# Attention scores computed turned, on 64x32 tiles of TensorE, in a fused attention and expert kernel

## What was changed

The states are laid out with the depth of a head on 64 partitions, two heads (h and h+4) one above the other. Each of the eight heads then has its own 64x32 tile of TensorE, whose product is that head's turned scores (32 x 512). ScalarE copies the turned scores to SBUF, TensorE transposes them, and ScalarE copies the scores of rows back in two halves. The column maxima are taken from the copy, the row maxima in halves. GpSimd scatters two chunks before the division and two behind it. x is loaded in pairs h, h+4, all behind `sread_made`; one layout of the gate weights is dropped, and the next batch's transposes wait for `rows_copied` where they waited for `col_exp`.

```diff
-            def scores(s, j):
-                wide = pairs_wide(j)
-                states = stT[:, :, :, :].rearrange("p q i n -> p (q i) n")
-                for c in range(CH):
-                    at = c * HN + j * 2 * NS
-                    last = nc.tensor.matmul(pA[:, at:at + wide * 2 * NS], xT[:, j, c * P:(c + 1) * P],
...
+            def score(s):
+                for k in range(2):
+                    pe.wait_ge(xT_copied[k], 2 * s + 2)
+                for j in range(PAIRS):
+                    for g in range(2):
+                        own = slice(g * D, (g + 1) * D)
+                        last = nc.tensor.matmul(bank(g)[NS * j:NS * (j + 1), :], stT[own, j, s, :], xT[own, j, :],
+                                                start=True, stop=True)
+                last.then_inc(score_made, 1)
...
+            def turn_scores(s, par):
+                pe.wait_ge(score_copied, 2 * s + 2)
+                for c in range(CH):
+                    for g in range(2):
+                        at = c * HN + g * P
+                        last = nc.tensor.transpose(pA[:, at:at + P], prob2T[par][:, g, c * P:(c + 1) * P], ident[:, :])
+                    if c % 2 == 1:
+                        last.then_inc(scores_turned, 1)
...
             def copy_scores(s, par):
                 act.wait_ge(score_made, s + 1)
-                nc.scalar.copy(prob[par][:, :, :], pA[:, :].rearrange("p (c n) -> p c n", c=CH)
-                               ).then_inc(score_copied, 1)
+                for g in range(2):
+                    nc.scalar.copy(prob2T[par][:, g, :], bank(g)).then_inc(score_copied, 1)
+
+            def copy_rows(s, par):
+                for half in range(2):
+                    act.wait_ge(scores_turned, 2 * s + half + 1)
+                    nc.scalar.copy(prob[par][:, 2 * half:2 * half + 2, :], bank(half).rearrange("p (c n) -> p c n", n=HN)
+                                   ).then_inc(rows_copied, 1)
...
             def exp_columns(s, par):
-                act.wait_ge(colmax_done, s + 1)
+                act.wait_ge(colmax_done, 2 * s + 2)
+                act.wait_ge(scores_turned, 2 * s + 2)
                 for g in range(2):
-                    last = nc.scalar.activation(prob2T[par][:, g, :], pA[:, g * NB:(g + 1) * NB], ACT.Exp,
+                    last = nc.scalar.activation(prob2T[par][:, g, :], prob2T[par][:, g, :], ACT.Exp,
...
             def softmax(s, par, reuse=None):
                 copy_scores(s, par)
                 copy_pT(s - 1)
+                copy_rows(s, par)
                 exp_columns(s, par)
...
-            def maxima(s, par):
-                dve.wait_ge(score_copied, s + 1)
-                nc.vector.tensor_reduce(rowmax[par][:, :], by_rows(par), AX.X, ALU.max).then_inc(rowmax_done, 1)
-                dve.wait_ge(scoreT_made, s + 1)
-                nc.vector.tensor_reduce(colmax[par][:, :], pA[:, :].rearrange("p (g s) -> p g s", g=2), AX.X,
-                                        ALU.max, negate=True).then_inc(colmax_done, 1)
+            def column_maxima(s, par):
+                for g in range(2):
+                    dve.wait_ge(score_copied, 2 * s + g + 1)
+                    nc.vector.tensor_reduce(colmax[par][:, g:g + 1], prob2T[par][:, g, :], AX.X, ALU.max, negate=True
+                                            ).then_inc(colmax_done, 1)
+
+            def row_maxima(s, par):
+                for half in range(2):
+                    dve.wait_ge(rows_copied, 2 * s + half + 1)
...
-                choose(r, par, 2 * s + 2)
+                choose(r, par, bank(7), between=lambda: copy_x(3, PAIRS * s + 4))
                 copy_slots(b)
-                maxima(s, par)
+                column_maxima(s, par)
+                dve.wait_ge(batch_ranked, r + 1)
+                find(r, par, CH, ROUTE * r + 6, ranks(CH))
+                row_maxima(s, par)
                 copy_turned_slots(b)
-                find(r, par, CH, ROUTE * r + 6, ranks(CH))
...
             def step(b, par, scattering=True):
                 shift(b, par)
                 if scattering:
-                    scatter(b - 2, par)
+                    scatter(b - 2, par, chunks=range(2))
                 divide(b, par)
+                if scattering:
+                    scatter(b - 2, par, chunks=range(2, CH))
...
             def load_x_next(b, par):
 
-                sp.wait_ge(x_half_used, b - 1)
-                load_x(sp, b, par, 0)
                 sp.wait_ge(sread_made, b - 1)
-                load_x(sp, b, par, 1)
+                for half in range(2):
+                    load_x(sp, b, par, half)
...
-                pe.wait_ge(col_exp, s)
+                pe.wait_ge(rows_copied, 2 * s)
                 for j in range(2):
                     transpose_x(j, par)
...
-                score(s, 2 * s + 1, 2 * s + 2)
+                score(s)
                 pe.wait_ge(prob_done, b + 1)
                 pe.wait_ge(xread_copied[1], 2 * r + 2)
+                pe.wait_ge(tally_done, r + 2)
                 turn_p(other)
                 pe.wait_ge(s_copied, b + 1)
                 pe.wait_ge(onehot_done, r + 1)
                 pe.wait_ge(tally_done, r + 1)
-                rank_rows(ranks(CH), par, CH, par)
-                pe.wait_ge(score_copied, s + 1)
-                turn_scores(par)
+                rank_rows(ranks(CH), par, CH, par).then_inc(batch_ranked, 1)
+                turn_scores(s, par)
                 pe.wait_ge(pT_copied, b + 1)
-                pe.wait_ge(tally_done, r + 2)
                 read_rows(b, 0)
+                pe.wait_ge(slots_found, r + 1)
                 turn_slots(b)
                 read_rows(b, 1)
                 pe.wait_ge(sread_copied, b + 1)
-                pe.wait_ge(slots_found, r + 1)
                 read_rows(b, 2)
```

More of the change, by code:

```diff
@@ L114, in build @@
         prob = [sb(early, f"prob{i}", [P, CH, HN]) for i in range(2)]
-        stT = sb(early, "stT", [P, 2, B * PAIRS // 2, 2 * NS])
+        stT = sb(early, "stT", [P, HALF, B, NS])
         p2 = sb(early, "p2", [P, CH, HN])
@@ L130, in build @@
         st_diag = sb(early, "st_diag", [P, B, 2 * GW])
-        gate_w = sb(early, "gate_w", [P, KD, 2, E])
         gate_by_half = sb(early, "gate_by_half", [P, KD, 2, E])
@@ L186, in build @@
         xin_loaded = [[sem(f"xin_loaded{i}_{k}") for k in range(2)] for i in range(2)]
-        x_half_used = sem("x_half_used")
         diag_zeroed = sem("diag_zeroed")
@@ L191, in build @@
         state_loaded = [sem(f"state_loaded{i}") for i in range(2)]
-        gate_loaded = sem("gate_loaded")
         consts_base = sem("consts_base")
@@ L202, in build @@
         score_copied = sem("score_copied")
-        scoreT_made = sem("scoreT_made")
+        scores_turned = sem("scores_turned")
+        rows_copied = sem("rows_copied")
         rowmax_done = sem("rowmax_done")
@@ L237, in build @@
         onehot_done = sem("onehot_done")
+        batch_ranked = sem("batch_ranked")
         ranks_made = sem("ranks_made")
@@ L335, in build, with turned_states @@
         SLOT_LOGITS = bank(1)[:, 0:ST * G8]
+        def turned_states(q, start, end):
+            return area[2 + q][:, :].rearrange("p (j m) -> p j m", j=2)[:, :, start * NS:end * NS].rearrange(
+                "p j (b n) -> p j b n", n=NS)
         HIDDEN = (bank(4), bank(5))
@@ L371, in build @@
         FIRST = 2
-        FIRST_PAIRS = (0, 2, 1, 3)
         def load_states(engine, g, start, end):
@@ L380, in load_states, with beside @@
                                  state[start:end, g * HALF + h].rearrange("b n d -> n b d")).then_inc(state_loaded[1 if start else 0], 16)
+        def beside(h):
+            return h % HALF * 2 + h // HALF
         def load_first_x(engine, half):
             for h in range(half * HALF, (half + 1) * HALF):
-                engine.dma_start(xin[0][:, :, h, :], x[0, h].rearrange("(p c) d -> p c d", c=CH)
-                                 ).then_inc(first_pair_loaded[h // 2], 16)
+                engine.dma_start(xin[0][:, :, beside(h), :], x[0, h].rearrange("(p c) d -> p c d", c=CH)
+                                 ).then_inc(first_pair_loaded[h % HALF], 16)
         def store_slots(engine, a, half):
@@ L393, in load_x @@
         def load_x(engine, b, par, half):
-            for h in range(half * HALF, (half + 1) * HALF):
-                engine.dma_start(xin[par][:, :, h, :],
+            for h in (2 * half, 2 * half + HALF, 2 * half + 1, 2 * half + 1 + HALF):
+                engine.dma_start(xin[par][:, :, beside(h), :],
                                  x[bass.ds(b, 1), h].rearrange("o (p c) d -> p (o c) d", c=CH)
@@ L404, in _ @@
             for n, w in enumerate((w_gate, w_ogate)):
-                sp.dma_start(gate_w[:, :, n, :], w.rearrange("(k p) e -> p k e", p=P)).then_inc(gate_loaded, 16)
+                for g in range(2):
+                    sp.dma_start(gate_by_half[g * D:(g + 1) * D, :, n, :],
```

(125 more changed lines are left out.)

1 line of the change is left out of this document (removed).

## The program it belongs to

```python
# B, H, S, Ns, D = 8, 8, 512, 32, 64
scores = scale * np.matmul(x, state.transpose(0, 1, 3, 2))      # rows: softmax over the 32 states
a = softmax(scores);   xread = np.matmul(a, state)
scores2 = scale * np.matmul(state, x.transpose(0, 1, 3, 2))     # the same scores, turned: softmax over 512
a2 = softmax(scores2); sread = np.matmul(a2, x)
attn = np.concatenate([xread, sread], axis=2)                   # 4352 rows of 512 after heads are merged
# then: each row goes to the expert of its largest gate logit (8 experts, 512 -> 1024 -> 512, relu),
# weighted by gate and output gate; then a dense layer 512 -> 2048 -> 512 with a piecewise quadratic between
```

## Where the time went without the edit

| | |
|---|---|
| median of three runs | 1306.15 us (1304.75 to 1306.26) |
| the profiled execution's span | 1303.3 us |
| busy share of the span: TensorE, VectorE, ScalarE, GpSimd | 99%, 73%, 31%, 29% |
| chain that ended last, TensorE's share | 94% |
| first score matmul of batches 0 to 7 starts at | 11.42, 23.01, 38.10, 52.30, 67.55, 81.74, 95.94, 110.14 us |
| granted TensorE clock | full in all 16 stretches of 10 us from 0 to 160 us |

### Profiler output for the unedited kernel

The page is one execution under the profiler, slowest core; times in us unless marked ns, Lnnn a source line. Parts: engine busy times, 40 slices in busy tenths (PEclk is TensorE's granted clock), DMA queues, the critical chain, the costliest instruction groups (busy, mean ns, idle before and its releaser), DMA issues.

```text
span 1303.3 us, 20787 instructions
## 1 busy us (share of the span) xinstructions
PE 1287.9 (99%) x6645; PEld 1067.0 (82%) x6646; DVE 951.7 (73%) x2036; ACT 409.0 (31%) x641; POOL 383.7 (29%) x212
## 2 busy tenths in 40 slices
PE   8998999999999999999999999999999999999998
PEld 6887888888888888888888888888888888888887
DVE  4777898999989889857677576675775766757444
ACT  3565333222223322422322222222222222222232
POOL 2487483596663659250000100100001001000010
PEclk9999999999999999999999999999999999999999
DMA  7976363766572747330010000100100001000000
GB/s 177 275 219 175 116 191 107 175 171 167 142 197 72 202 135 215 129 113 17 25 41 17 34 17 17 40 16 14 36 19 37 16 16 40 16 8 33 1 33 17
DMA packets 105675, 113.61 MB, mean 87 GB/s; under 512 B 50321, under 2 KB 69777, under 8 KB 105105
## 3 DMA queue, kind: packets, MB, share of 16 engines
q1 hardware_dynamic: 64016, 64.60, 18.6%
q10 hardware_dynamic: 35136, 30.42, 8.7%
q0 software_dynamic: 6464, 17.86, 3.7%
HBM read 69.83 MB, written 43.02 MB: 87 GB/s over the span
## 4 chain that ended last, share of the span: by engine, by line
PE 94%; DVE 2%; ACT 1%; SPq 1%; DMA 1%; issue 0%; ACTq 0%; POOL 0%; DVEq 0%
PE area L1885 28%; PE area L1899 28%; PE area L1834 16%; PE area L1789 16%; PE area L1565 2%; PE area L1585 1%; SPq L395 1%; PE area L1595 1%; DVE colmax L1092 1%; PE area L1552 0%; ACT prob L718 0%; DVE rowmax L1090 0%; PE area L1607 0%; ACT p L714 0%; DMA st_diag<-in_state 0%
## 5 line engine op out<-in xcount | busy, mean ns | idle before, releaser
L1885 PE MATMUL area<-ys,W 128*128 128x512 f32 (+1 forms) x1728 | 394.2, 377 | 0.0
L1899 PE MATMUL area<-W,gs 128*128 128x512 f32 x1632 | 393.5, 389 | 0.0
L1885 PEld LDWEIGHTS area<-ys,W 128*128 128x128 f32 x1728 | 313.3, 188 | 61.1
L1899 PEld LDWEIGHTS area<-W,gs 128*128 128x128 f32 x1632 | 305.3, 188 | 62.9 <-DVE gs L1447 0.2
L1348 DVE STREAM_TRANSPOSE area<-hrow 32x256 f32<-32x256 f32 x576 | 262.7, 456 | 38.9 <-ACT hrow L804 30.3
L879 ACT ACTIVATE gate<-gate,half_col 128x512 f32<-128x512 f32 (+1 forms) x144 | 100.8, 700 | 376.3 <-DVE gate L1437 374.6
L1437 DVE TENSOR_SCALAR gate<-area 128x512 f32<-128x512 f32 (+1 forms) x144 | 95.3, 662 | 159.1 <-PE area L1885 159.0
L1834 PE MATMUL area<-W,hs 128*128 x888 | 210.5, 393 | 0.0
L681 POOL DMA_INDIRECT out<-orow,out_row x32 | 30.8, 964 | 592.5 <-ACT orow L895 504.2
L1789 PE MATMUL area<-W,xs 128*128 x864 | 201.9, 389 | 0.0
L1834 PEld LDWEIGHTS area<-W,hs 128*128 128x128 f32 x888 | 164.9, 188 | 40.7 <-issue 7.7
(11 more groups left out here) (221 smaller groups left out, 763.0 us busy)
## 6 DMA issues: line engine op xcount, KB each, us to landing
stage<-in_moe_w SPq DMA_DIRECT2D x64, 256.0 KB
stage<-in_moe_w SPq DMA_DIRECT2D x16, 1024.0 KB
sorted_y<-ytile ACTq DMA_DIRECT2D x38, 256.0 KB
tile_y<-ytile ACTq DMA_DIRECT2D x38, 256.0 KB
xtile<-slot_x ACTq DMA_DIRECT2D x144, 64.0 KB
yrow<-sorted_y SPq DMA_DIRECT2D x32, 256.0 KB, 2.6
xin<-in_x SPq DMA_DIRECT2D x60, 128.0 KB, 3.3
stage<-in_moe_w_in SPq DMA_DIRECT2D x4, 1024.0 KB
```

The costliest lines, as they stand in the source:

```text
L1885: last = nc.tensor.matmul(HIDDEN[n % 2][:, 0:width], wq[:, wp, :], ys[par][:, yp, k, 0:width], start=(k == 0 and wp == HI and yp == HI), s ...
L1899: last = nc.tensor.matmul(SUMS[a], gs[n % 2][:, gp, a * P:(a + 1) * P], W[:, q // 2 + 2, wp, at:at + DM], start=(n == 0 and gp == HI and w ...
```

## Timing with the edit

The kernel now needs 0.70% more time.

| | before | changed |
|---|---|---|
| median time | 1305.80 us (1304.75 to 1306.26, 4 runs) | 1314.82 us (1312.97 to 1315.90, 4 runs) |
| ratio to before, 95% interval | | 1.0070 [1.0057, 1.0083] |
| the profiled execution's span | 1303.3 us | 1311.2 us (time 1312.97 us) |
| TensorE, VectorE, ScalarE, GpSimd busy | 99%, 73%, 31%, 29% | 97%, 74%, 32%, 29% |
| first score matmul of batches 0 to 7 | 11.4, 23.0, 38.1, 52.3, 67.5, 81.7, 95.9, 110.1 | 11.0, 21.2, 36.9, 49.9, 66.5, 81.6, 97.2, 112.7 us |

The change is slower by 9.0 us, or 0.7%. In the two profiled executions the spans differ by 7.9 us, and the last two rows of the table split that: batch 4 starts 1.1 us earlier; batches 4 to 7 then lose 3.6 us; the end of attention loses 0.8 us more; and between the experts' first and last matmul, in code that the change doesn't touch, another 4.6 us are lost.

What follows compares the result with a forecast made beforehand. TensorE works back to back, but GpSimd's chain was taken to bound the four split steps, which gain nothing. Four earlier batches give 9.6 us, less 4 for late x, plus 1 from the last: 6.6 us faster, 1299.5 us, range 1293 to 1306.

Steps and rivals of the forecast that it cites:

- TensorE's work falls by 1.6 to 2.7 us a batch: Attention batches: scores on tiles take 1.1 to 2.2 us instead of 3.79; a pure TensorE bound gives 12 to 20 us.
- the four steps with a weight split gain nothing, at 14.3 us each: Attention steps with GpSimd's split: its new order takes about 14.3 us against 14.2, so the gain is about nothing.
- four batches ahead of them give 2.4 us each, less 4 us for late x: Batches ahead of the split steps: 9.6 us gained in all, 4 us taken off for full DMA queues.
- The DMA term: Batches ahead of the split steps: DMA queues are full and x loads start later, so 4 us are taken off.
- the last batch gives back 1 us: Last attention batch, without a split and with earlier division: about 1 us faster.
- The rival: Attention: longer score chain delays shift and division 1 us in each of eight batches, x late; 1310 us; slower given 0.10.

Runs made afterwards that it cites:

- the last variant: The changed kernel with 206 more TensorE instructions, the find's rank taken from PSUM and the record's copy put behind the division of the columns; 1308.73 us.
- the two before it: The changed kernel with 206 more TensorE instructions, 1312.55 us, and the same with the find's rank taken from PSUM, 1310.85 us.

## Looking back

### Why the prediction was wrong

The prediction was 1299.5 us, 6.6 us faster, range 1293 to 1306; the kernel takes 1314.82 us, 9.0 us slower.

**The main cause has two parts, and the larger is not in the new scores.** Of the 7.9 us between the two profiled executions 4.6 us are lost at the end of the experts' stage. There TensorE stands still for 3.4 us with no semaphore to wait for, and the clock is then at its lower level (1.2 GHz) for 3.4 us. The change makes TensorE's program 50 instructions longer, and with that a spot at which instructions come late falls into that code. This is shown from both sides. The kernel before with nothing but 64 more instructions in its opening took 1313.09 us against 1305.69, with the same kind of gap, 14 instructions earlier in the code, as its program is 14 instructions longer. And the changed kernel with 206 more, 256 over the kernel before, lost the gap, its expert stage being 410.6 us long (410.8 before the change, 415.4 with it). The other part is 3.6 us in batches 4 to 7, through a hold of VectorE by GpSimd. The prediction had no term for either.

**That TensorE's work falls by 1.6 to 2.7 us a batch: right, at the upper end.** The scores took 1.09 us for 3.79. (Over eight batches these bounds make 12.7 to 21.5 us, where the prediction said 12 to 20; its sum doesn't use that.)
**That the four steps with a weight split gain nothing, at 14.3 us each: the failed step.** GpSimd makes a part of the first expert's weights in these steps (the split, 4.5 us). From batch 4 to batch 7 they took 15.1, 15.6 and 15.4 us. The prediction added up GpSimd's own work (scatters, split, shift, division) and VectorE's and ScalarE's exponential and sum between, and let the shift follow the split at once. It didn't, by 1.54 us in the step shown: the new order of VectorE puts the routing's find, on four numbers a partition, ahead of the row maxima for which the shift waits, and so into the split. The find was held until the split ended, 2.70 us for what took 0.17 us in batches without a split. Two variants of the changed kernel with 206 more TensorE instructions (1312.55 us) test this. With the find's rank taken from PSUM the find took 0.15 us, but the next copy from SBUF to SBUF was held instead (2.81 us) and the kernel still took 1310.85 us. With that copy moved away as well the steps were 14.2, 14.6 and 13.8 us and the kernel took 1308.73 us. That is 3.8 us under the same code with both held (intervals of the ratio to before 1.0010 to 1.0029 and 1.0028 to 1.0055). The Trainium skill, SBUF — State Buffer, section Who interferes with whom, says that a VectorE instruction with two SBUF inputs contends with a GpSimd instruction that reads SBUF, and that one in a two-port mode, which copies and tensor_scalar can enter, blocks fully when GpSimd's was issued first. These traces agree: the find, the copy and the first step of the column sum (1.27 us under the shift) ended with GpSimd's instruction, while reductions that ran during the split took no longer than elsewhere (two in 1.28 us).

**That four batches ahead of them give 2.4 us each, less 4 us for late x: too high.** Batch 4 started 1.1 us earlier, not 5.6. The DMA term was the right kind. x for batch 4 arrived at 60.0 us where it had arrived at 62.5, TensorE waited 3.5 us for it, and then came 3.4 us at the lower clock. With 2.9 MB of zeros moved out of x's way batch 4 started 2.7 us earlier and the kernel took 1311.64 us, about 3 us less than the change. Between batches 1 and 2 the step grew from 15.1 to 15.7 us instead of shrinking, as TensorE waited 1.7 us for GpSimd's division, for which it hadn't waited there before.

**That the last batch gives back 1 us: wrong in sign.** From batch 7's scores to the experts 0.8 us were lost. TensorE waited 2.3 us there for ScalarE's copy of a part of the rows, where it had waited 1.4 us.

In sum, the profiled executions are 14.5 us apart from the forecast: 4.6 us of late instructions, 4.5 us of gain in the first batches that didn't come, 3.6 us of hold and 1.8 us at the end of attention.

**The rival** was 1310 us by a longer chain that delays the shift by 1 us a batch, with x late besides. The side was right, and x was late; but the delay was 1.2 us a batch in the last batches only, and by the hold, not by the chain of copies. That its figure is nearer to the measured one is luck, as it had no term for the 4.6 us of late instructions.

**What stays open.** Whether the change would pay without any late instructions: this wasn't measured. The version with the late gap removed had a stop of 1.9 us in its first batch, where batch 1 started 14.5 us behind batch 0 instead of 10.2 us, and the best version, with both holds taken out, was still slower than the kernel before (ratio 1.0019, 1.0010 to 1.0029). That no semaphore of the kernel released TensorE is seen, and that the gap goes with the position of the code is shown. That TensorE waits for instructions the traces bear out: at each of the five late gaps a transfer of 16 KB of instructions begins within 0.7 us of TensorE's standing still, the first on its queue in some 370 us, and TensorE goes on 1.4 to 1.5 us after it has ended. In the four kernels without the late gap a piece had come some 43 us ahead. Why it comes late at that position, just behind the loops over the tiles, stays open. The Trainium skill, Runtime: NRT & Kernel Launch, section Instruction fetch mechanics, tells of a refill in blocks of 256 instructions, its cost mostly hidden, and of branches that break the prefetch. That 256 more instructions removed the gap and brought one transfer more (31 for 30) agrees; and of the 30 transfers of the changed kernel only one stopped the matmuls without a releaser, for 3.4 us. Putting the row maxima ahead of the find helped nothing (1314.88 us), alone or with the moved zeros (1314.58 us).

### What to carry to other kernels

Where TensorE never waits, a change in its number of instructions is a change of its own: before you credit or blame a rewrite, look for gaps with no releaser in code that the diff doesn't touch, and run the old kernel with as many idle instructions added. When an order of work is changed, list each small VectorE instruction that reads only SBUF and is no reduction, and lay it against GpSimd's long ones; one that falls into them lasts until they end, and the price is paid by whatever stands behind it in VectorE's order. Where three engines are all near the limit of a step, a saving on one is bounded by the chains of work on the other two, and the waits that the new order creates belong into their sums.

### What the runs showed of the hardware that was not expected

- 64 more instructions in TensorE's opening made the experts' stage 500 us later 6.3 us longer: a gap of 3.0 us without a releaser, and 6.8 us at the lower clock.
- At all eight such stops of these runs TensorE went on 1.4 to 1.5 us after a 16 KB transfer of instructions had ended, which took 0.9 to 1.3 us.
- Such a stop also comes in straight code: 2.2 us inside 64 products of 64 columns, of whose 128 matmul records TensorE had just worked off 125 in 1.45 us, at some 12 ns each (the last variant; 1.9 and 2.5 us in the two before it).
- A VectorE instruction that waits for GpSimd's split isn't next in line: with the row maxima ahead of the find, GpSimd's shift, started 0.65 us after the find had begun to wait, ran first, and the find went on to the end of the shift (72.71 to 75.30 us).
- Taking one held instruction out of the way passed the hold on to the next (0.15 us for the find, then 2.81 us for a copy).
- An idle stretch of TensorE did not always bring the lower clock. Behind the stop of 3.36 us in the changed kernel it came for 3.4 us, and 24 matmuls took 6.90 us instead of 5.70. Behind the stop of 2.84 us at the same instruction, with the row maxima ahead of the find, it didn't: the 24 took 5.62 us, and the experts' stage 413.7 us instead of 415.4.
